# Moving the steps of attention by some slots in a fused attention and feed-forward kernel

## The diff under test

It moves steps by some slots, gives item 8 one more slot (DRAIN), moves a few loads and one split of the weights, and packs the raw early items closer together. So packed, item 32 (the first late one) overlaps item 31 in the buffer, and its loads, with those of item 33, wait for the splits of item 31. A triple in AT is (kind 0, kind 1, kind 2).

```diff
-DRAIN = 6
+DRAIN = 7
 AT = {
-    "score": (0, 0, 0), "score_c": (0, 0, 7), "turn": (8, 12, 14), "turn_b": (0, 0, 15),
-    "turn_c": (0, 0, 19), "weigh": (12, 19, 21), "k_hi": (-6, -9, -14), "q_hi": (-4, -8, -11),
-    "v_hi": (6, 9, 6), "exp": (4, 3, 0), "exp_b": (4, 3, 2), "exp_c": (0, 0, 7),
-    "pt_hi": (9, 10, 10), "pt_hi_b": (0, 0, 14), "pt_hi_c": (0, 0, 15), "move": (13, 16, 21),
-    "q_lo": (-3, -7, -6), "max": (1, 0, 0), "max_b": (2, 0, 2), "max_c": (0, 0, 7),
-    "inv": (5, 4, 2), "inv_b": (5, 4, 6), "inv_c": (0, 0, 11), "pt_lo": (11, 12, 14),
-    "pt_lo_b": (0, 0, 18), "pt_lo_c": (0, 0, 19), "add": (12, 21, 23), "k_lo": (-4, -10, -14),
-    "norm": (3, 3, 0), "norm_b": (5, 3, 5), "norm_c": (0, 0, 8), "x_hi": (15, 0, 5),
-    "x_lo": (16, -3, 0), "begin_b": (17, 9, -12), "begin_c": (17, -10, -18), "begin_d": (17, 8, -20),
-    "begin": (16, -5, -12), "v_lo": (5, 7, 7),
+    "score": (0, 0, 0), "score_c": (0, 0, 7), "turn": (9, 12, 10), "turn_b": (0, 0, 12),
+    "turn_c": (0, 0, 19), "weigh": (12, 17, 21), "k_hi": (-6, -9, -14), "q_hi": (-4, -8, -11),
+    "v_hi": (6, 9, 6), "exp": (4, 3, 0), "exp_b": (4, 3, 2), "exp_c": (0, 0, 7),
+    "pt_hi": (9, 11, 10), "pt_hi_b": (0, 0, 12), "pt_hi_c": (0, 0, 15), "move": (13, 16, 21),
+    "q_lo": (-5, -7, -6), "max": (1, 0, 0), "max_b": (1, 0, 2), "max_c": (0, 0, 7),
+    "inv": (4, 4, 2), "inv_b": (5, 4, 6), "inv_c": (0, 0, 11), "pt_lo": (10, 12, 14),
+    "pt_lo_b": (0, 0, 18), "pt_lo_c": (0, 0, 19), "add": (13, 18, 23), "k_lo": (-4, -10, -13),
+    "norm": (3, 2, 0), "norm_b": (8, 3, 5), "norm_c": (0, 0, 8), "x_hi": (14, 0, -1),
+    "x_lo": (16, -2, -3), "begin_b": (17, 1, -6), "begin_c": (17, -5, -4), "begin_d": (17, 1, -4),
+    "begin": (16, -3, -10), "v_lo": (8, 8, 7),
 }
-SPLIT_AT = ((1, 3, 6, 9, 12, 17, 20, 24), (8, 10, 16, 18, 22, 26, 30, 34))
-LOAD_AFTER = ((-1, 1, 3, 6, 8, 11, 12, 13), (-1, 8, 11, 12, 13, 15, 16, 17))
+SPLIT_AT = ((1, 3, 6, 9, 12, 17, 20, 24), (8, 10, 16, 18, 22, 26, 30, 35))
+LOAD_AFTER = ((-1, 1, 4, 7, 9, 11, 12, 13), (-1, 8, 10, 12, 13, 15, 16, 17))
...
         def raw_qk(n):
-            at = (n % 2) * QKV_COLS[1]
+            at = (n % 2) * QKV_COLS[late(n)]
...
         def raw_v(n):
-            at = (n % 2) * 5 * D
+            at = (n % 2) * chunks_of(n) * D
...
+            def same_kind_of_raw(n):
+                return n < ITEMS and n not in (HEADS, HEADS + 1)
...
             def after_split(n):
                 sp.wait_ge(q_lo_made, n + 1)
                 sp.wait_ge(k_lo_made, n + 1)
-                if n + 2 < ITEMS:
+                if same_kind_of_raw(n + 2):
                     load_qk(n + 2)
+                if n == HEADS - 1:
+                    load_qk(HEADS)
+                    load_qk(HEADS + 1)
```

More of the change, by code:

```diff
@@ L495, in after_split @@
                 sp.wait_ge(k_lo_made, n + 1)
-                if n + 2 < ITEMS:
+                if same_kind_of_raw(n + 2):
                     load_qk(n + 2)
+                if n == HEADS - 1:
+                    load_qk(HEADS)
+                    load_qk(HEADS + 1)
             def after_split_v(n):
                 sp.wait_ge(v_lo_made, n + 1)
-                if n + 2 < ITEMS:
+                if same_kind_of_raw(n + 2):
                     load_v(n + 2)
+                if n == HEADS - 1:
+                    load_v(HEADS)
+                    load_v(HEADS + 1)
             def load_first(which, pair):
```

## The program it belongs to

```python
scores = q @ k.T / 8, masked to block_i >= block_j
attn = exp(scores - max(scores)) / (sum + 1e-9)
x = (attn @ v), heads side by side: 2304 x 512
h = x @ w_in;  g = h if h >= 1, 0 if h <= -1, (h + 1) ** 2 / 4 between;  x = g @ w_out
h = x @ w2_in; g = h * cos(h);                                          out = g @ w2_out
```

## The kernel as it stood

| | |
|---|---|
| median of 3 runs | 1025.19 us (1024.96 to 1032.27) |
| profiled execution, time / span | 1032.27 us / 1030.5 us |
| TensorE busy | 994.0 us (96%) |
| VectorE / ScalarE / GpSimd busy | 681.8 / 587.0 / 418.4 us |
| mean granted TensorE clock | 0.991 |
| TensorE idle, 0 to 120 us / 120 to 500 us | 17.4 / 11.9 us |
| load of a late query and key item, 480 KB | 3.4 us from issue to landing |

### One profiled run, no edit

The page is one execution under the profiler, slowest core; times in us unless marked ns, Lnnn a source line. Parts: engine busy times, 40 slices in busy tenths (PEclk is TensorE's granted clock), DMA queues, the critical chain, the costliest instruction groups (busy, mean ns, idle before and its releaser), DMA issues.

```text
span 1030.5 us, 19754 instructions
## 1 busy us (share of the span) xinstructions
PE 994.0 (96%) x7400; PEld 942.7 (91%) x7400; DVE 681.8 (66%) x1614; ACT 587.0 (57%) x1232; POOL 418.4 (41%) x446
## 2 busy tenths in 40 slices
PE   6799999999999999999999999999999999999998
PEld 6689999999998998999999998999999999999996
DVE  6777778777777777787732387565565655656554
ACT  6678767666665666666632366445444454444543
POOL 4588665656454545464522221222222222222222
PEclk9889999999999999999999999999999999999999
DMA  5344222211211212112000153010110101001000
GB/s 169 120 137 141 102 72 92 92 59 55 95 52 56 94 52 92 59 52 98 27 24 20 62 176 131 1 41 9 32 41 0 41 0 41 19 22 41 0 21 21
DMA packets 30887, 63.33 MB, mean 61 GB/s; under 512 B 3680, under 2 KB 11872, under 8 KB 30816
## 3 DMA queue, kind: packets, MB, share of 16 engines
q1 hardware_dynamic: 29664, 58.21, 17.8%
q10 hardware_dynamic: 1152, 4.19, 1.1%
HBM read 52.95 MB, written 9.44 MB: 61 GB/s over the span
## 4 chain that ended last, share of the span: by engine, by line
PE 75%; DVE 13%; ACT 6%; issue 4%; POOL 1%; DMA 0%; ACTq 0%; POOLq 0%; DVEq 0%
PE hidden L1253 32%; PE acc L1272 18%; PE acc L1286 12%; PE heads_out L1166 4%; PE scores L1119 4%; PE turned L1135 2%; DVE q_parts L859 2%; DVE pt_lo L913 1%; ACT probs L687 1%; DVE stats L878 1%; DVE wout_lo L961 1%; DVE work L981 1%; DVE x_lo L975 1%; ACT g_hi L784 1%; DVE stats L884 1%
## 5 line engine op out<-in xcount | busy, mean ns | idle before, releaser
L616 POOL TENSOR_TENSOR g_lo<-work,g_hi 128x512 fp32r<-128x512 f32 x144 | 188.1, 1306 | 440.1 <-ACT g_hi L784 439.8
L1253 PE MATMUL hidden<-x_hi,win_hi 128*128 128x256 f32 x1128 | 319.9, 284 | 1.8 <-DVE work L986 1.8
L1253 PE MATMUL hidden<-x_hi,win_lo 128*128 128x256 f32 x1128 | 316.5, 281 | 1.9 <-POOL v_parts L592 1.0
L1253 PE MATMUL hidden<-x_lo,win_hi 128*128 128x256 f32 x1128 | 315.3, 280 | 0.0
L1253 PEld LDWEIGHTS hidden<-x_hi,win_lo 128*128 128x128 f32 x1128 | 214.6, 190 | 3.6 <-POOL v_parts L592 1.2
L1253 PEld LDWEIGHTS hidden<-x_hi,win_hi 128*128 128x128 f32 x1128 | 212.4, 188 | 5.8 <-DVE work L986 2.0
L1253 PEld LDWEIGHTS hidden<-x_lo,win_hi 128*128 128x128 f32 x1128 | 212.5, 188 | 3.5
L1286 PE MATMUL acc<-g_hi,wout_lo 128*128 128x256 f32 x576 | 162.1, 282 | 10.9 <-DVE pt_lo L913 10.4
L1286 PE MATMUL acc<-g_hi,wout_hi 128*128 128x256 f32 x576 | 166.4, 289 | 0.2 <-ACT y_stage L767 0.2
L1286 PE MATMUL acc<-g_lo,wout_hi 128*128 128x256 f32 x576 | 160.4, 278 | 0.0
L586 POOL TENSOR_SCALAR probs<-probs,stats 128x320 f32<-128x320 f32 (+2 forms) x160 | 98.6, 620 | 136.8 <-DVE stats L908 135.8
(11 more groups left out here) (121 smaller groups left out, 1916.7 us busy)
## 6 DMA issues: line engine op xcount, KB each, us to landing
qk_raw<-qk_late SPq DMA_DIRECT2D x32, 480.0 KB, 3.4
qk_raw<-qk_early SPq DMA_DIRECT2D x32, 256.0 KB, 2.7
v_raw<-v_late SPq DMA_DIRECT2D x32, 160.0 KB, 3.4
x_raw<-x_scratch SPq DMA_DIRECT2D x9, 512.0 KB, 3.4
out<-y_stage SPq DMA_DIRECT2D x36, 128.0 KB, 2.4
x_raw<-w_in SPq DMA_DIRECT2D x8, 512.0 KB, 4.0
y_stage<-w_out SPq DMA_DIRECT2D x8, 512.0 KB, 3.5
x_scratch<-y_stage ACTq DMA_DIRECT2D x8, 512.0 KB, 2.6
```

The lines of the kernel that those rows point to most:

```text
L616: nc.gpsimd.tensor_tensor(g_lo[:, m % G_RING, :], work[:, m % 2, :], g_hi[:, m % G_RING, :], ALU.subtract).then_inc(g_lo_made, 1)
L1253: last = nc.tensor.matmul(into, w[:, p, c, half * P:(half + 1) * P], x[:, c, :], start=(i == 0), stop=(i == len(products) - 1))
```

## Measured

Slower: a run takes 0.68% more time than it did.

| | before | after |
|---|---|---|
| median of 5 runs | 1024.96 us (1023.68 to 1032.27) | 1032.27 us (1031.98 to 1033.27) |
| profiled execution, time / span | 1032.27 / 1030.5 us | 1033.74 / 1031.9 us |

The ratio is 1.0068, with a 95% interval of 1.0054 to 1.0082: the kernel is slower by 7.0 us by the ratio (the medians differ by 7.3). That is within 1% and on the side opposite to the forecast of 1020 us, and it lies outside the range of 1010 to 1029.

What follows compares the result with a forecast made beforehand. The prediction took TensorE to bound the kernel. It summed 7 us gained, less 1 for earlier transposes waiting and 0.7 for the late load, to about 5 us off 1025.2: 1020 us, between 1010 and 1029.

Steps and rivals of the forecast that it cites:

- TensorE bounds; only its idle time can come back: Whole kernel: the change can only return time in which TensorE stands idle or runs at a lower clock.
- The transposes come 2 us earlier: Late items: transpose in slot 10 instead of 14, about 2 us earlier; 7 of 10.4 us of TensorE's waits gained.
- The earlier transposes wait 1 us themselves: Late items: about 5 instead of 7 us from score to normalised tile, so transposes may wait, 1 us in all.
- The strongest way to the other side: Late items: transposes wait for VectorE's inverses and GpSimd in most of 32 items, 16 us against 7 gained, for 1034 us.
- A ScalarE stall of 1.4 us at the first late load: First late query and key load: issued 2 us ahead of use, landing takes 3.4 us; 0.7 us reaches TensorE.
- The normalise behind the weight split: Opening: item 7's second normalise goes behind the weight split of 2.31 us, in a low-clock stretch; counted as 0.
- the addition behind the maxima: Opening: the addition placed behind the maxima only exchanges one link of a loop for another; counted as 0.

## Looking back

### Why the prediction was wrong

**Main cause.** The change made the kernel 7.0 us slower (ratio 1.0068). The loss falls into three parts, all ahead of the late items' stretch, which begins near 190 us, and nothing comes back later. TensorE does the same 6048 feed-forward matmuls in the same order in every kernel, and "late" below is by how much one of them starts later than in the kernel before.

- *Items 9 to 31 (kind 1), about 2.5 us (2.2 by the times, 2.7 by TensorE's position).* The weighing with v was moved from slot 19 to 17, while ScalarE's pt_hi moved from 10 to 11 and the low half of v from 7 to 8. In the first two tiles of feed-forward work, TensorE then waited 0.3 to 0.8 us longer in each of four places. With the five steps of kind 1 put back alone, the kernel took 1030.05 us, 2.2 us less than with the whole change, and TensorE was 2.86 instead of 5.57 us late when it came to the late items.
- *The opening, about 2.2 us.* The opening alone, put into the kernel before, made it 2.2 us slower (1026.66 against 1024.45 us). About 1.2 us of it are one normalise on GpSimd that came to stand behind a weight split of 2.37 us. Which of the other moved steps costs the rest was not tried.
- *The load of the first late item, about 1.6 us.* With the buffers and loads put back alone the kernel took 1030.44 us, 1.8 us less, and the loss at the passage fell from 2.30 to 0.70 us.

These parts sum to 6.3 us of the 7.0. For the first and the third the times alone would not do, since the intervals of the ratios overlap with the one of the whole change; TensorE's position in the traces shows them. With kind 1, the loads and the one normalise undone together, the kernel took 1026.02 us, against 1025.74 of the kernel before in the same set of runs (two of ten executions took 1033 us or more, and with them the ratio is 1.0025).

**Step by step.**

- *"TensorE bounds; only its idle time can come back."* Right. But the idle time was counted only as something to win. The opening and the first tiles, where VectorE and GpSimd are the ones waited for, had the most idle time to make longer.
- *"The transposes come 2 us earlier, more than the longest wait of 1.9 us: 7 of 10.4 us are gained."* This is the step that failed. The matmuls 864 to 3264, all of the late items, took 0.3 us longer with the change than without. The wait for pt_lo went from 10.4 to 8.3 us, and new waits of 1.7 us for a normalised tile took that back. The low half of the transposed tile (pt_lo, VectorE) was not waiting for its rounded half (pt_hi, ScalarE). In the kernel before, ahead of TensorE's ten waits, VectorE went straight from its step before into pt_lo nine times, with pt_hi done 0.2 to 2.0 us earlier; once it stood 0.44 us for pt_hi. The second longest of them, in the kernel before (start, length, what, on the chain that ended last):

```profile
233.75 1.44 DVE x_lo L975 x2
...
236.00 0.56 DVE q_parts L859
...
236.58 0.57 DVE pt_lo L913
...
237.19 0.39 PE acc L1286
```

  VectorE was behind with its own list: in the kernel after, at the same place, it did the halves of x, four small steps and the queries' low half, 3.4 us of work without a pause from 241.66 to 245.04 us, with pt_lo at its end, after 1.02 us of waiting for x. In seven of the ten places of the kernel before the last pause of VectorE was of another kind: 0.7 to 1.5 us for ScalarE's exponential of the third tile, whose inverse stands ahead of pt_lo in its list. The totals of three waits, of ScalarE, VectorE and TensorE, had been read as one chain. They have different counts (38, 24 and 10), and most of the first belongs to a step that the change leaves alone: 29.6 of ScalarE's 39.9 us, in 27 of 38 waits, were for the third transpose, which stays in slot 19 with its pt_hi in slot 15, and 8.1 us for items of kind 1. For the late first transposes that were moved it was 2.2 us in four waits. The two steps in the kernel before, for the same item:

```profile
234.14 0.48 ACT L696 ACTIVATE pt_hi<-turned 128x384 fp32r<-128x384 f32 x1
...
237.94 0.44 ACT L696 ACTIVATE pt_hi<-turned 128x320 fp32r<-128x320 f32 x1 [2.32 <-PE turned L1135]
```

  The third transpose in turn stands behind TensorE's own wait at 237.19 us, so this wait of ScalarE follows from the wait that it was held to cause. With the change ScalarE's waits for transposes came to 43.6 us. Moreover the wait carries the name of the last of several things needed: with pt_lo two slots earlier, TensorE waited 11.3 us for the queries' low half, the gap of 1.57 us in the place above became one of 1.44 us, and the kernel took 1039.38 us.
- *"The earlier transposes wait 1 us themselves."* They waited 1.7 us, in two places. The mechanism was right.
- *"The strongest way to the other side: such waits in most of the 32 late items, 16 us, for 1034 us."* That figure came near the measured 1032.3 us by luck. The late items lost 0.3 us in all; the rest of the loss lies ahead of them.
- *"A ScalarE stall of 1.4 us at the first late load, half of it reaching TensorE."* The mechanism was right and the size was off. The load was issued at 173.28 us, when ScalarE had just finished the step in front of its use, since it waits for the low halves of item 31 and not for a slot number. ScalarE stood 3.37 us, the whole landing time:

```profile
172.96 0.38 ACT L712 ACTIVATE part_sum<-heads_out 64x256 f32<-64x256 f32 x1 [0.33 <-PE heads_out L1176]
176.70 0.68 ACT L678 ACTIVATE k_hi<-qk_raw 128x576 fp32r<-128x576 f32 x1 [3.37 <-DMA qk_raw<-qk_late]
177.29 0.29 ACT L720 ACTIVATE v_parts<-v_raw 128x128 fp32r<-128x128 f32 x1
177.49 0.47 ACT L706 ACTIVATE pt_hi<-turned 128x384 fp32r<-128x384 f32 x1
```

  The keys for which it stood were not urgent. The v of an earlier item behind them in its order was, and TensorE waited 1.04 us for it at 178.18 us. The Trainium skill, "PSUM — Partial Sum Buffer", section "Engine vs sequencer instructions", says that the queues of ScalarE, VectorE and GpSimd are strict FIFO. By that rule a step behind the keys must wait with them, and the trace agrees: v_parts started only at 177.29 us.
- *"The normalise behind the weight split, and the addition behind the maxima: I count 0."* The first was seen and wrongly priced: it is about 1.2 of the opening's 2.2 us. The second does not exist. Where steps of several items share a slot, the older item's step goes first, and VectorE still adds (35.88 us) ahead of the next maximum (36.47 us).
- *Not counted at all: kind 1.* The weighing two slots (about 1 us) earlier with pt_hi one slot later was in the diff, and is the largest part of the loss. The trace before showed TensorE waiting at the weighing already (3.0 us in seven waits, 0.8 us at the longest), which said that there was little room to come earlier. Of the 2.5 us, 0.8 are one wait for v's low half and the rest three waits at the weighing; the steps were not put back one by one.

### What to carry to other kernels

A wait may be shortened by an earlier step only if that step ended last for the engine in the middle. Look at that engine's own timeline just ahead of the gap before you price the change: with work back to back there, moving its input earlier gains nothing. Totals of waits with different counts are not a chain; split each by tile first, since most of a total may belong to a step that the change does not move (here 29.6 of 39.9 us). Price a consumer's earlier slot like a producer's later one, and judge a late load by what stands behind its first use in the engine's order, not by how urgent its data are.

### What the runs showed of the hardware

TensorE went from the granted clock of 2.4 GHz to 1.2 GHz near 44 us, after the gaps before the last items alone. The stretch at half clock was 13.7 us long in the kernel after, and 10.2 or 6.8 us in the other kernels. TensorE's lateness at matmul 96 followed it: 2.56 us with 13.7, and 1.1 to 1.2 us with 10.2 (the loads put back) and 6.8 (pt_lo in slot 12), with the same opening. At matmul 192 these three were 2.93, 2.74 and 2.84 us late. What the clock had cost was back 20 us later, since TensorE arrived later at waits for other engines that then were shorter: the one for VectorE near 64 us was 0.5 us long in the two kernels with the shorter stretch and is absent from the kernel after. In this stretch, where another engine ends the waits, a lower TensorE clock cost little.

Near 75 us, seven of the eight traces have another 3.4 us at half clock, right behind two gaps of 0.8 and 1.0 to 1.8 us. The kernel with the opening alone has the same two gaps (1.02 and 0.79 us) and kept the full clock. It was 0.42 us late at matmul 192 and 1.84 us at matmul 288, so there too what the full clock had gained was gone behind the next waits.

Near 320 us it is otherwise. After the same gap of 1.8 to 1.9 us, the clock fell to half for 3.4 us in four of the eight traces (before, after, the one normalise put back, pt_lo in slot 12) and did not in the other four. There it cost 1.4 to 1.5 us of the position that was not given back: the kernel with the opening alone went from 2.28 us late at matmul 1440 to 0.76 at 1536 against the trace of before. So two traces must be compared ahead of such a stretch, or with it in both.
